# q times state as 64x64 products on row and column halves into two PSUM banks, and logits in 64-column halves

**Trace summary.** How to read it: one execution, slowest core, us unless ns; L and a number is a source line. 1 busy time by engine, 2 the same in 40 slices (tenths; PEclk the granted TensorE clock), 3 DMA queues, 4 the chain that set the end, 5 groups by cost and what they waited for, 6 DMA issues and landing times.

```text
span 1455.8 us, 26762 instructions
## 1 busy us (share of the span) xinstructions
PE 1424.0 (98%) x8005; PEld 1237.0 (85%) x8006; DVE 763.1 (52%) x1876; ACT 485.1 (33%) x1000; POOL 128.0 (9%) x143
## 2 busy tenths in 40 slices
PE   6899999999999999999999999999999999999997
PEld 6788988989898989898989898878888888888885
DVE  3587666576666576666576755652141134344411
ACT  3443233323232323233323221433242235345422
POOL 2000000000000000000000000121111111111111
PEclk8999999999999999999999999999999999999999
DMA  8644242214334214333211112533141124344410
GB/s 179 147 109 98 78 98 78 66 45 98 78 92 84 66 45 98 78 86 89 58 53 44 44 45 41 179 104 101 40 147 42 41 80 150 121 153 155 157 43 33
DMA packets 176414, 128.92 MB, mean 89 GB/s; under 512 B 95098, under 2 KB 147978, under 8 KB 176332
## 3 DMA queue, kind: packets, MB, share of 16 engines
q1 hardware_dynamic: 167516, 105.43, 27.5%
q0 software_dynamic: 7872, 21.09, 4.5%
q10 hardware_dynamic: 944, 1.33, 0.4%
HBM read 100.59 MB, written 28.51 MB: 89 GB/s over the span
## 4 chain that ended last, share of the span: by engine, by line
PE 92%; DVE 2%; DMA 2%; ACT 2%; issue 1%; SPq 1%; POOL 0%; ACTq 0%; POOLq 0%; DVEq 0%
PE psAcc L1472 26%; PE psH L1460 26%; PE psAcc L1591 15%; PE psH L1570 15%; PE psO L1580 2%; PE psO L1409 2%; PE psO L1379 1%; PE psQ L1551 1%; DMA AR<-in_v_dram 1%; DMA AR<-rows,uid 1%; PE psY L1428 1%; DVE W L1075 0%; PE psQ L1437 0%; DMA lists<-meta,slot 0%; ACT XG L774 0%
## 5 line engine op out<-in xcount | busy, mean ns | idle before, releaser
L1460 PE MATMUL psH<-XG,W 128*128 128x384 f32 x2304 | 433.6, 337 | 3.3 <-DVE W L1077 2.0
L1472 PE MATMUL psAcc<-W,XG 128*128 128x512 f32 x1728 | 435.0, 397 | 0.0
L1460 PEld LDWEIGHTS psH<-XG,W 128*128 128x128 f32 x2304 | 408.6, 188 | 20.2 <-issue 4.1
L1472 PEld LDWEIGHTS psAcc<-W,XG 128*128 128x128 f32 x1728 | 316.6, 188 | 68.0 <-issue 7.4
L774 ACT ACTIVATE XG<-AR 128x128 fp32r<-128x128 f32 (+1 forms) x384 | 132.3, 364 | 543.6 <-DVE AR L1107 518.1
L1570 PE MATMUL psH<-W,XG 128*128 (+1 forms) x996 | 252.0, 402 | 1.2 <-DVE W L1085 1.1
L1591 PE MATMUL psAcc<-W,XG 128*128 (+1 forms) x984 | 243.8, 397 | 0.0
L1104 DVE TENSOR_SCALAR AR<-psH,acol 128x384 f32<-128x384 f32 x192 | 118.4, 617 | 226.7 <-PE psH L1460 221.6
L1570 PEld LDWEIGHTS psH<-W,XG 128*128 128x128 f32 x996 | 182.0, 189 | 38.7 <-DVE W L1085 1.5
L1591 PEld LDWEIGHTS psAcc<-W,XG 128*128 128x128 f32 x984 | 182.5, 189 | 38.0 <-issue 0.9
L1283 DVE TENSOR_TENSOR XG<-psO,XG 128x512 fp32r<-128x512 f32 x82 | 56.6, 691 | 219.5 <-ACT XG L832 219.5
(11 more groups left out here) (203 smaller groups left out, 793.7 us busy)
## 6 DMA issues: line engine op xcount, KB each, us to landing
AR<-in_moe_w_dram SPq DMA_DIRECT2D x68, 512.0 KB, 5.4
AR<-in_k_dram SPq DMA_DIRECT2D x16, 576.0 KB, 5.2
rows<-AR SPq DMA_DIRECT2D x36, 256.0 KB, 2.1
AR<-rows SPq DMA_DIRECT2D x132, 64.0 KB, 2.0
AR<-in_v_dram SPq DMA_DIRECT2D x14, 576.0 KB, 6.9
xr<-AR SPq DMA_DIRECT2D x30, 256.0 KB, 6.3
AR<-xr SPq DMA_DIRECT2D x120, 64.0 KB
AR<-in_q_dram SPq DMA_DIRECT2D x112, 48.0 KB, 2.1
```

The costliest lines, as they stand in the source:

```text
L1460: mm = pe.matmul(psH[f % 2][:, 0:TILE], w_in_v[:, wp, cc, f * P:(f + 1) * P], xT[:, b, xp, cc, :], start=(cc == 0 and (wp, xp) == PARTS[0] ...
L1472: mm = pe.matmul(psAcc[m][:, :], gT[:, f % 2, gp, m * P:(m + 1) * P], w_out_v[:, wp, f, :], start=(f == 0 and (gp, wp) == PARTS[0]), stop= ...
```

**Old kernel.**

- median of 3 runs: 1454.39 us
- lowest and highest run: 1454.11 and 1457.49 us
- profiled execution, span: 1455.8 us
- profiled execution, own time: among the three runs, not marked apart
- mean granted TensorE clock: 0.992 of full speed
- TensorE matmul busy: 1424.0 us (98%), 8005 records
- TensorE weight load busy: 1237.0 us (85%)
- VectorE busy: 763.1 us (52%)
- ScalarE busy: 485.1 us (33%)
- GpSimd busy: 128.0 us (9%)

**Task.**

```python
# q, k, v: (8 batches, 8 heads, 576 positions, 64), float32
kv  = einsum('bhsd,bhse->bhde', k, v)          # one 64x64 state per batch and head
out = einsum('bhsd,bhde->bhse', q, kv)
x   = out / sqrt(mean(out * out, -1) + 1e-6) * g_norm      # -> (4608, 512)
h   = x @ w_in                                  # 512 x 2048
y   = (max(h, 0) + alpha * min(h, 0)) @ w_out   # 2048 x 512
logits = y @ w_gate                             # 8 experts
e   = argmax(logits)
gate = softmax(logits)[e] * sigmoid(y @ w_output_gate)[e]
result = gate * (max(y @ w1[e], 0) @ w2[e])     # 512 x 1024 x 512, the expert of each token
```

**Change tried.** The two banks psO and psY become one tensor of two banks. q times state (except for the first tile) takes, for each of four pairs of heads, each half of the 128 rows and each head of the pair, a 64x64 piece of q as the stationary operand and the 64x64 state of that head as the moving one; head 0 of a pair sits on rows 0 to 63 of the array and writes the first bank, head 1 sits on rows 64 to 127 and writes the second, and the row half of the group chooses the columns. ScalarE reads both banks in one instruction. The logits' sum in each tile and the last tile's logits are done in two products of 64 columns where one of 128 stood. `logit_parts` waits for the evacuation of the last group, since psY is now used by both.

```diff
-        psQ, psO, psY = pb("psQ"), pb("psO"), pb("psY")
+        psQ = pb("psQ")
+        psOY = ctx.enter_context(nc.psum_tensor("psOY", [P, 2, 512], F32))
+        psO, psY = psOY[:, 0, :], psOY[:, 1, :]
...
-                nc.scalar.activation(o_sb[:, j, :], psO[:, :], ACT.Copy)
+                by_head = psOY[:, :, 0:CH * D].rearrange("p r (c e) -> p c r e", c=CH)
+                nc.scalar.activation(o_sb[:, j, :].rearrange("p (c r e) -> p c r e", c=CH, r=2), by_head, ACT.Copy)
                 act.wait_ge(ss_set, 3 * a + j)
                 act.wait_ge(x_lo, 3 * a)
-                nc.scalar.activation(sq_sb, psO[:, :], ACT.Square).then_inc(o_set, 1)
+                nc.scalar.activation(sq_sb.rearrange("p (c r e) -> p c r e", c=CH, r=2), by_head, ACT.Square
+                                     ).then_inc(o_set, 1)
...
-                for bl, _, p0, n in group_place(c, j):
-                    for cc in range(CH):
-                        mm = pe.matmul(bank[p0:p0 + n, cc * P:(cc + 1) * P], src[:, cc, p0:p0 + n],
-                                       kvbd[:, bl, cc, :], start=True, stop=True)
+                owner = {p: bl for bl, _, p0, n in group_place(c, j) for p in range(p0, p0 + n, D)}
+                for cc in range(CH):
+                    for p in range(0, P, D):
+                        for r in range(2):
+                            mm = pe.matmul(psOY[p:p + D, r, cc * D:(cc + 1) * D],
+                                           qT[r * D:(r + 1) * D, cc, p:p + D],
+                                           kvbd[r * D:(r + 1) * D, owner[p], cc, r * D:(r + 1) * D],
+                                           start=True, stop=True, tile_position=(r * D, p))
                 mm.then_inc(o_mm, 1)
...
                 for m in range(TG):
-                    mm = pe.matmul(psQ[:, m * 2 * E:(m + 1) * 2 * E], parts[:, m * P:(m + 1) * P], adder,
-                                   start=True, stop=True)
+                    for p in range(0, P, D):
+                        mm = pe.matmul(psQ[p:p + D, m * 2 * E:(m + 1) * 2 * E], parts[:, m * P + p:m * P + p + D],
+                                       adder, start=True, stop=True, tile_position=(0, p))
                     mm.then_inc(lg_mm, 1)
...
                     if before and s == 6:
+                        if ahead:
+                            pe.wait_ge(o_set, 3 * a + 3)
                         logit_parts(t - 1)
...
                 for cc in range(CH):
-                    mm = pe.matmul(psY[:, m * 2 * E:(m + 1) * 2 * E], tail_yT[m][:, cc, :], wg[:, cc, :],
-                                   start=(cc == 0), stop=(cc == CH - 1))
+                    for p in range(0, P, D):
+                        mm = pe.matmul(psY[p:p + D, m * 2 * E:(m + 1) * 2 * E], tail_yT[m][:, cc, p:p + D],
+                                       wg[:, cc, :], start=(cc == 0), stop=(cc == CH - 1), tile_position=(0, p))
                 mm.then_inc(lg_mm, 1)
```

More of the change, by code:

```diff
@@ L1404, in q_times_kv @@
                 pe.wait_ge(kv_set, halves)
-                bank = (FIRST_O if is_first(a) else [psO] * TG)[j]
-                src = (first_qT if is_first(a) else [qT] * TG)[j]
-                for bl, _, p0, n in group_place(c, j):
-                    for cc in range(CH):
-                        mm = pe.matmul(bank[p0:p0 + n, cc * P:(cc + 1) * P], src[:, cc, p0:p0 + n],
-                                       kvbd[:, bl, cc, :], start=True, stop=True)
+                if is_first(a):
+                    for bl, _, p0, n in group_place(c, j):
+                        for cc in range(CH):
+                            mm = pe.matmul(FIRST_O[j][p0:p0 + n, cc * P:(cc + 1) * P], first_qT[j][:, cc, p0:p0 + n],
+                                           kvbd[:, bl, cc, :], start=True, stop=True)
+                    mm.then_inc(o_mm, 1)
+                    return
+                owner = {p: bl for bl, _, p0, n in group_place(c, j) for p in range(p0, p0 + n, D)}
+                for cc in range(CH):
+                    for p in range(0, P, D):
[4 more added lines that the diff above has]
+                                           start=True, stop=True, tile_position=(r * D, p))
                 mm.then_inc(o_mm, 1)
```

**Predicted.** TensorE was taken as the bound. Gains of 4.1 us (plain groups), 2.7 (two-batch groups), 2 (logits' sum) and 1 (last logits) made 9.8 us, less about 2.4 for imperfect overlap: 7.4 us, so 1447 us, range 1441 to 1458.

**Outcome.**

| | before | after |
|---|---|---|
| median | 1456.8 us (8 runs) | 1449.41 us (8 runs) |
| lowest to highest | 1454.11 to 1460.92 | 1447.34 to 1453.05 |
| profiled execution: own time, span | span 1455.8 | 1449.74, 1447.9 |
| mean granted TensorE clock | 0.992 | 0.996 |
| TensorE matmul busy, records | 1424.0 us, 8005 | 1415.8 us, 8855 |

The account below looks back on a forecast made before the run.

Parts of the forecast that it names:

- What bounds the kernel: Dense stage: TensorE, 92% of the chain that ended last, sets the time; ScalarE's reads of two banks have slack.
- The row halves overlap: q times state: four 64x64 pieces run at once, 16 ns a record, half of k times v's 32 ns.
- The strongest way to the other side: q times state: row halves don't overlap, 32 ns a record, 1.02 us a group, 1460 us; slower by over 0.3%: chance 0.13.
- The plain groups: q times state, 29 groups holding one batch: 0.80 to about 0.66 us each, 4.1 us gained.
- The groups of two batches: q times state, four groups of 16 records: some 1.33 us before, 0.67 us gained each, 2.7 us in all.
- the logits' sum: Each of 11 tiles: 0.67 us for 6 records becomes 0.38 us for 12; 2 us gained with some entry and exit.
- The last logits: Last tile's logits, 24 records before: might give 1 us, but other waits there may take it.
- The allowance: Whole sum of 9.8 us: about 2.4 us taken off for imperfect overlap of the four pieces, leaving 7.4 us.

**Why the prediction was right in its time and wrong in some of its terms.**

The forecast was 1447 us, 7.4 us faster than the 1454.39 us known then; measured are 1449.41 against 1456.8 us, ratio 0.9954 (0.9941 to 0.9967), 6.7 us faster. The main cause of the gain is q times state as 64x64 products on all four quadrants of TensorE's array at once: with that part alone changed the kernel took 1448.36 against 1454.95 us, ratio 0.9954 (0.9940 to 0.9968). By the steps of the dense layer it is worth 5.8 us, of which 3.6 us come from only four of the 33 groups. A step is `hidden`, the small work (here one group) and `output`; a plain group holds one batch and had 8 records, the four others hold two batches and had 16.

**What bounds the kernel.** The prediction said that TensorE bounds the dense stage, that a change in its queue shows in the time, and that ScalarE's reads of two banks have slack. That held: issuing the old products twice made each plain step 0.89 us longer and the kernel 30 us slower (1489.92 against 1459.67 us, one run each). ScalarE's two reads of a group took 0.58 and 0.59 us before and after, and TensorE shows no new wait for them.

**The row halves overlap.** It took half of the 32 ns a record that k times v shows with column halves alone, 16 ns; with the products of the changed kernel issued twice, a record costs 14.6 ns. With the two row halves in turn instead of alternating, the same 32 records took 0.90 us in place of 0.63 us from block start to `output`, and the kernel was no longer faster (1456.10 against 1454.95 us, ratio 1.0017). The strongest way to the other side was that the row halves don't overlap and the time becomes 1460 us; another order of the loops was enough for a loss, though a smaller one. The Trainium skill, "TensorE: Matmul & The Clock Gate", The mechanism, says that products in different tiles of the array overlap; the two orders of these traces agree.

**The plain groups were mis-sized.** This is the step that failed: it reckoned the gain of a plain group from the block's own slot, 0.80 us before and 0.51 us of records plus 0.15 us for going into and out of the tiled form after, which makes 0.14 us a group and 4.1 us over 29. The slot came out as it said, or better: 0.63 us for 0.81 us. But the large work on both sides of it took longer in the new form, `hidden` ahead of it 2.18 us where it took 2.11, `output` behind it 2.20 us where it took 2.16, so the whole step went from 5.08 to 5.01 us only, 2.2 us over the 29. Held against a step without small work (4.19 us) the records went from 0.89 to 0.47 us, nearly by half, and a fixed part went from 0.00 to 0.35 us: about 0.16 us in the block, 0.07 us in `hidden` and 0.12 us in `output`. Four fifths of what the records gained was given back so. The Trainium skill, "TensorEngine Tiling (Array Packing)", Key Properties, says that changing the tiling mode drains the engine; the fixed 0.35 us, against 0.00 us for the old form that stays in one mode with its neighbours, agrees. That the drain is what the 0.35 us consist of isn't shown.

**The groups of two batches were under-sized.** It gave them 4 x 0.67 = 2.7 us; they gave 3.6 us, 5.91 to 5.01 us a step. The 1.33 us that it read for one before was the busy time of 1.58 us less the overlap of a plain group, 0.25 us; from its start to `output` such a group took 1.52 us (496.26 to 497.78), and with what its neighbours lost 5.91 - 4.19 = 1.72 us. Its products used half of the array's columns, so these steps paid a fixed part already, and eight records in a row used the same half. Swapping two loops of the kernel before gave 5.42 us a step, 2.0 of the 3.6 us, with no new form.

**The logits.** It put 2 us on the logits' sum over 11 tiles; the steps show 1.2 us: 0.22 us where k times v follows, in the same column form, and nothing where it stands alone (4.84 to 4.86 us). The same reading failed here: the slot of the sum alone went from 0.59 to 0.46 us, but `hidden` ahead of it from 2.10 to 2.20 us and `output` behind it from 2.15 to 2.20 us. The last logits gave 1.1 us, 2.60 to 1.51 us, against 1 us said.

**The allowance.** It took 2.4 us off for imperfect overlap of the four pieces. No such loss shows (14.6 ns a record); that it stood in for the time lost in the neighbours was luck. By steps the gains sum to 5.8 + 1.2 + 1.1 = 8.1 us, and 6.7 us were measured (4.8 to 8.6).

**What stays open.** The parts don't add up in the times: q times state alone 0.46% faster, the logits alone 0.31% (0.20 to 0.43), both together 0.46%. The sums by steps, 5.8, 2.3 and 8.1 us, lie inside the intervals of the first and the third; for the logits alone, 4.5 us (2.9 to 6.3) were measured and 2.3 us stand in the steps. Here the clock has a share: over the runs it was 0.9947 with the logits alone changed and 0.9937 before, and 0.001 of 1455 us is 1.5 us, an estimate that takes TensorE as busy throughout.

The profiles show where. The stretch behind the dense stage took between 534.1 us (the logits alone changed) and 541.5 us in the profiles of these kernels, 540.1 us in that of the kernel before. In the kernel before TensorE waits near 975 us for a gathered tile of the experts, and the twelve products that follow take 4.59 us, in a stretch with a mean granted clock of 0.95, that is with some of it at 1.2 GHz, the lower of the two levels. From the timeline and the stretches of the kernel before (the second fence: length, busy time and records of TensorE's products, its weight loads, VectorE, ScalarE and GpSimd, then granted clock, DMA share, GB/s), and then the same stretches of the kernel with the logits alone changed:

```profile
971.87 3.02 PE L1570 MATMUL psH<-W,XG 128*128 128x512 f32 x12
977.33 0.65 PE L1551 MATMUL psQ<-ident,AR 128*128 128x128 f32 x4 [2.44 <-DMA AR<-rows,uid]
977.74 4.59 PE L1591 MATMUL psAcc<-W,XG 128*128 128x512 f32 x12
```

```profile
930.00:965.00 35.00, 34.24 (x171) 27.98 (x170) 20.16 (x82) 9.34 (x18) 7.82 (x7) 0.95 0.26 92
965.00:1000.00 35.00, 32.56 (x165) 26.45 (x164) 15.14 (x18) 14.96 (x21) 6.03 (x5) 0.95 0.49 160
```

```profile
930.00:965.00 35.00, 34.41 (x189) 28.12 (x189) 21.97 (x85) 11.76 (x20) 7.51 (x7) 1.00 0.28 92
965.00:1000.00 35.00, 33.55 (x164) 27.47 (x164) 14.18 (x18) 14.74 (x22) 7.78 (x7) 1.00 0.52 168
```

In the profile with the logits alone changed the wait was 1.45 us and the twelve products took 3.00 us. The other stretch at 0.95 has twelve products at 4.58 us too. So some 3.2 us of the 6.0 us between the two profiles are clock, 1.0 us is the shorter wait and 1.1 us the last logits. Whether the faster logits make such waits rarer or shorter, or one profile was luckier than the other, wasn't tried.

**What to carry to other kernels.**

Read the gain of a small piece of work from the whole step around it, from one large block to the next, and not from the piece's own busy time: here the groups' busy time fell by 14 us and the time of their steps by 5.8 us. A block in a tiled form of TensorE (products on 64 rows or columns of the array) between full-array products pays a fixed price, 0.35 us in this kernel, and more than half of it is paid outside the block's own slot, so it is worth most where the work is long or stands beside work in the same form. Within a tiled form let neighbouring products differ in row half and column half; and where products already use half of the array, look whether all of one half stand in a row: swapping two loops brought 2.0 of the 3.6 us there.

**What the runs showed of the hardware.**

- float32 products of 64x64 that use the four quadrants in turn cost 14.6 ns a record. Products on 96 rows that alternate two column halves cost 29 ns with 64 moving columns (k times v, pairs every 58 ns in the trace), full 128x128 products with 128 moving columns 112 ns.
- The fixed price of the tiled form doesn't grow with the records: it was 0.35 us with 32 and with 64 of them. It is about the same for forms that halve the columns alone: a step with k times v alone took 5.92 us, which is 5.92 - 4.19 - 48 x 0.029 = 0.34 us, and the groups of two batches with their loops swapped had 0.36 us.
- With the two row halves in turn TensorE still ran products of both side by side around the turn: the block was 0.27 us longer and not the 0.47 us of strict pairs.
- Halving the weight columns of six short records (16 moving columns each) brought nothing when they stood alone between full-array products, 4.84 against 4.86 us a step, and 0.22 us when a block in the same column form followed.
